# Attention and two gated layers on one core: sums of tile 0's up-weights made from its raw blocks, and the vector work of the weight preparation put into odd blocks

## The chip, the cores and the metric

The kernel runs on one core of a Trainium2 chip. A core has TensorE (PE in the profile), VectorE (DVE), ScalarE (ACT), GpSimd (POOL) and SyncE (SP), which here issues every DMA. The metric is the time of one execution on the device in microseconds; the kernel before took 1758.36 us, the median of 3 runs (1755.55 to 1759.67).

## The reference

Chunked attention over 8 x 8 heads of 576 positions, then two gated layers over the 4608 tokens, the second one with a row norm ahead of it:

```python
scores = scale * np.matmul(q_c, k_c.transpose(0, 1, 2, 4, 3))      # chunks of 64 positions
scores = scores - np.max(scores, axis=-1, keepdims=True)
attn = np.exp(scores)
attn = attn / (np.sum(attn, axis=-1, keepdims=True) + 1e-09)
out = np.matmul(attn, v_c)
...
g = x @ w_gate                                                     # 4608 x 512 by 512 x 1536
silu = g * (1.0 / (1.0 + np.exp(-g)))
x = (silu * (x @ w_val)) @ w_out                                   # 1536 x 512
...
xn = x / np.sqrt(np.mean(x * x, axis=-1, keepdims=True) + 1e-06) * rms_g
# and the same gated layer with the second set of weights on xn
```

## The kernel before

The 4608 tokens are 9 tiles of 512. Tile 0 goes through the first layer alone, and through the second layer alone at the very end. The other 8 tiles go in 4 pairs for each layer. A pair's products are made with 7 block products instead of 8, which need sums of blocks of the weights and of the inputs. Each fp32 value is split into a high part (ScalarE, a copy rounded to fp32r) and a low part (DVE or POOL, raw minus high), and each product runs in three passes of TensorE (high x high, high x low, low x high).

**Tile 0, layer 1** (called the odd phase in the code) has 12 blocks, f = 0 to 11. In block f, TensorE makes the gate product (`odd_up` into `up_a`), the scores of one later attention unit (`scores(UNITS + f)`, for f < 8), the value product (`up_e`), transposes of the unit before, the down product of block f - 1 and the weighted sum. The up weights of a block are loaded raw into one of 4 slots of `ow` (`load_odd_up`), split (`split_up_hi`, `split_up_lo` on DVE and POOL, the low part in place over the raw one) and stored to DRAM (`store_odd_up`) for the pairs.

**Weight preparation** ("preps"): the pairs also need the sums of blocks. `PREP` lists 108 pieces k; each is loaded into one of 4 buffers of `prep_raw`, summed by POOL in four subtractions that depend on each other (`sum_prep`, lines 1346 to 1352), split by ScalarE (`split_prep_hi`) and by DVE for even k or POOL for odd k (`split_prep_lo`), and stored (`store_prep`). The tables `ODD_PREP_AT` and `PREP_AT` say which piece is begun in which block.

**Pairs** have 12 blocks n = 12 q + f each, 96 in all, and in a block 7 steps i of one up product each, with a down product (`down`) of two blocks before behind most of them. Hidden values are joined for two blocks at a time: at an even block DVE makes the sums S1, S2 and the product 12, POOL makes S3 and S4, ScalarE splits all seven parts (`split_h_hi`) and DVE or POOL make the low parts (`split_h_lo`). TensorE takes them from step 2 of that even block on: 11, S1, S2, 12, S3 at steps 2 to 6, S4 and 22 at steps 0 and 1 of the next. At f = 9 to 11 of a pair POOL makes the sums of the next pair's inputs (`x_sum`, `split_x_lo`). Attention units of the next pair (q < 3) and the row norms (q > 2: `square` on POOL, `invert` and `normalize` on DVE) run beside the products, at places that `UNIT_AT` and `NORM_AT` set.

Every engine takes its instructions in the order in which they are written, one function per engine, and waits on semaphores. So one instruction that waits holds up all behind it on its engine. The loop of SyncE over tile 0's blocks is in this order before:

```python
store_odd_up(f)
if f and f + 3 < FC:
    load_odd_up(0, f + 3)
...
for k in ODD_PREP_AT[f]:
    load_prep(k)
if f + 1 < 2 * UNITS:
    load_qk(UNITS + f + 1)
    load_v(UNITS + f + 1)
if f:
    for k in ODD_PREP_AT[f - 1]:
        store_prep(k)
```

and ScalarE's in block f: gate activation, exponential, copy of the transposes, `odd_high(0, f)`, then `split_prep_hi(k)` for the pieces begun in this same block, then `keep_x(UNITS + f - 1)`, which empties the PSUM banks that the next scores write, then `split_up_hi(f + 2)`.

## Time and profile before

| | us |
|---|---|
| median of 3 runs | 1758.36 |
| the profiled execution | 1759.37 |
| its span, from the first to the last instruction | 1757.6 |
| of it outside the span | 1.8 |
| TensorE busy in the span | 1686.9 (96%) |
| VectorE busy | 1252.5 (71%) |
| ScalarE busy | 868.1 (49%) |
| GpSimd busy | 979.0 (56%) |
| packets of the DMA engines, share of 16 engines | 75.6% |

Busy time is the sum of the times in which an engine's instructions run. TensorE leaves 70.7 us of the span idle, and part of its busy time runs at the lower of two clocks. The stretch of tile 0 ends at 166 us; the pairs follow until about 1650 us, and tile 0 of the second layer ends the program.

### The profile page before, as it was taken

What the parts mean: (1) busy time and instruction counts of PE and PEld (TensorE: products, weight loads), DVE (VectorE), ACT (ScalarE), POOL (GpSimd) and SP (SyncE); (2) the same over time, 40 slices, a digit from 0 to 9 for tenths busy, and PEclk for the clock granted to TensorE, in tenths of its full rate; (3) what the DMA queues carried; (4) which work ended last, traced back from release to release, by engine and by line L of the source; (5) the groups of instructions that cost most, each with busy time, mean ns of one, the idle gap of its engine ahead of it and who ended that gap; (6) DMA issues with size and microseconds to landing.
All of it is one profiled execution on the core that took longest, in us unless ns stands there. A gap on an engine that the chain in (4) does not pass through costs nothing.

```text
span 1757.6 us, 26808 instructions
## 1 busy us (share of the span) xinstructions
PE 1686.9 (96%) x9379; PEld 1359.2 (77%) x9379; DVE 1252.5 (71%) x1680; ACT 868.1 (49%) x1435; POOL 979.0 (56%) x826
## 2 busy tenths in 40 slices
PE   7897999999999999999999999999999999999999
PEld 5676777777777778777877777787878787888787
DVE  5455677777768777778887878777877787766711
ACT  5664566547555667544544544443444344434311
POOL 3547666755458355776678676655565556533200
PEclk9998999999999999999999999999999999999999
DMA  7989899689987998789878987675567556655662
GB/s 281 353 314 322 297 321 299 223 283 333 304 265 241 328 299 285 245 309 316 269 243 299 330 282 236 221 252 189 189 222 252 188 189 207 242 189 189 232 228 85
DMA packets 265189, 454.76 MB, mean 259 GB/s; under 512 B 14560, under 2 KB 125152, under 8 KB 263904
## 3 DMA queue, kind: packets, MB, share of 16 engines
q1 hardware_dynamic: 265056, 453.04, 75.6%
q8 instruction: 76, 1.25, 0.3%
q14 instruction: 57, 0.47, 0.1%
HBM read 358.62 MB, written 94.37 MB: 258 GB/s over the span
## 4 chain that ended last, share of the span: by engine, by line
PE 54%; DVE 15%; issue 7%; DMA 2%; POOL 1%; SPq 0%; ACT 0%; DVEq 0%
PE up_b L682 13%; PE up_e L682 9%; PE up_a L682 8%; PE dn_b L713 7%; PE dn_e L713 5%; PE dn_a L713 5%; DVE acc L930 4%; DVE h_lo L914 4%; PE up_e L723 2%; DVE h_sum L898 2%; PE up_a L723 2%; DMA prep_raw<-wu_in 1%; DVE xraw L945 1%; DVE x_lo L871 1%; DVE kp L939 1%
## 5 line engine op out<-in xcount | busy, mean ns | idle before, releaser
L682 PE MATMUL up_b<-x_hi,wu 128*128 128x512 f32 x1152 | 404.0, 391 | 2.8 <-DVE h_even L881 2.0
L682 PE MATMUL up_e<-x_hi,wu 128*128 128x512 f32 x768 | 275.4, 399 | 2.0 <-POOL x_lo L1383 2.0
L682 PE MATMUL up_a<-x_hi,wu 128*128 128x512 f32 x768 | 267.7, 389 | 0.8 <-DMA wu<-wu_kept 0.8
L682 PEld LDWEIGHTS up_b<-x_hi,wu 128*128 128x128 f32 x1152 | 216.3, 188 | 53.1 <-DVE h_even L881 5.0
L713 PE MATMUL dn_b<-h_hi,wd 128*128 128x512 f32 x576 | 226.3, 393 | 6.8 <-DVE h_lo L914 6.5
L930 DVE TENSOR_TENSOR acc<-dn_b,acc 128x512 f32<-128x512 f32 x256 | 175.1, 684 | 72.2 <-PE dn_b L713 71.5
L682 PE MATMUL up_b<-x_lo,wu 128*128 128x512 f32 x576 | 224.5, 390 | 0.0
L1407 POOL TENSOR_TENSOR h_lo<-h_even,h_hi 128x512 fp32r<-128x512 f32 x48 | 65.0, 1353 | 262.7 <-ACT h_hi L1180 262.7
L930 DVE TENSOR_TENSOR acc<-dn_e,acc 128x512 f32<-128x512 f32 x176 | 120.3, 684 | 120.5 <-PE dn_e L713 120.4
L1388 POOL TENSOR_TENSOR h_even<-gate,h_even 128x512 f32<-128x512 f32 x96 | 140.0, 1467 | 74.0 <-DVE h_even L886 59.8
L682 PEld LDWEIGHTS up_e<-x_hi,wu 128*128 128x128 f32 x768 | 144.6, 188 | 35.0 <-issue 2.4
L713 PE MATMUL dn_e<-h_hi,wd 128*128 128x512 f32 x384 | 152.2, 396 | 18.9 <-DVE h_lo L914 18.6
L682 PEld LDWEIGHTS up_a<-x_hi,wu 128*128 128x128 f32 x768 | 144.1, 188 | 31.2 <-DMA wu<-wu_kept 1.2
L914 DVE TENSOR_TENSOR h_lo<-h_sum,h_hi 128x512 fp32r<-128x512 f32 x144 | 160.2, 1139 | 1.3 <-POOL h_sum L1401 1.3
L1163 ACT ACTIVATE gate<-up_b 128x512 f32<-128x512 f32 x96 | 57.4, 597 | 196.8 <-PE up_b L682 196.1
L682 PE MATMUL up_e<-x_lo,wu 128*128 128x512 f32 x384 | 150.3, 391 | 0.0
L1180 ACT ACTIVATE h_hi<-h_sum 128x512 fp32r<-128x512 f32 x192 | 120.3, 626 | 60.8 <-DVE h_sum L898 52.2
L713 PE MATMUL dn_a<-h_hi,wd 128*128 128x512 f32 x384 | 149.4, 389 | 0.0
L682 PE MATMUL up_a<-x_lo,wu 128*128 128x512 f32 x384 | 149.4, 389 | 0.0
L713 PEld LDWEIGHTS dn_b<-h_hi,wd 128*128 128x128 f32 x576 | 108.4, 188 | 35.7 <-issue 9.7
L1109 ACT ACTIVATE prep<-prep_raw 128x512 fp32r<-128x512 f32 x108 | 66.4, 626 | 127.6 <-POOL prep_raw L1352 79.6
L682 PEld LDWEIGHTS up_b<-x_lo,wu 128*128 128x128 f32 x576 | 108.3, 188 | 22.2
(239 smaller groups left out, 3670.6 us busy)
## 6 DMA issues: line engine op xcount, KB each, us to landing
wu<-wu_kept SPq DMA_DIRECT2D x96, 1024.0 KB, 6.1
wu<-wu_kept SPq DMA_DIRECT2D x96, 768.0 KB, 7.9
wd<-wd_kept SPq DMA_DIRECT2D x108, 512.0 KB, 5.4
wd<-wd_kept SPq DMA_DIRECT2D x96, 384.0 KB, 6.9
wu_kept<-prep SPq DMA_DIRECT2D x96, 256.0 KB, 2.9
prep_raw<-wu_in SPq DMA_DIRECT2D x72, 256.0 KB, 6.9
wu_kept<-ow SPq DMA_DIRECT2D x12, 1024.0 KB, 6.4
wd_kept<-prep SPq DMA_DIRECT2D x48, 256.0 KB, 2.9
```

Source lines behind the costliest of these rows:

```text
L682: mm = pe.matmul(up_ps[BANK_OF[i]][:, :], wu[:, slot, c, wp, W_AT[i], :], (x_hi, x_lo)[xp][:, i, c, :], start=OPENS[i] and c == 0 and z == ...
L713: mm = pe.matmul(dn_ps[BANK_OF[j]][:, :], wd[:, slot, wp, W_AT[j], :], (h_hi, h_lo)[hp][:, j, :], start=OPENS[j] and z == 0, stop=z == 2, ...
L723: mm = pe.matmul(to[:, :], ow[:, slot, k % 2, wp, BLOCK_AT[of], :], (x_hi, x_lo)[xp][:, xi, k % 2, :], start=k == 0 and z == 0, stop=k == ...
L871: dve.tensor_tensor(x_lo[:, j, :, :], of, x_hi[:, j, :, :].bitcast(fp32), ALU.subtract).then_inc(x_lo_dve, 1)
L898: dve.tensor_tensor(h_sum[:, 1, :], h_buf(2 * g, 0), h_buf(2 * g + 1, 0), ALU.add).then_inc(h_sum_dve, 1)
L914: dve.tensor_tensor(h_lo[:, j, :], of, h_hi[:, j, :].bitcast(fp32), ALU.subtract).then_inc(h_lo_dve, 1)
L930: dve.tensor_tensor(to, dn_ps[of][:, :], to, ALU.add).then_inc(acc_done, 1)
L1109: act.activation(hi, raw, ACT.Copy).then_inc(prep_hi, 1)
L1163: act.activation(gate[:, t, :], up_ps[t][:, :], ACT.Silu).then_inc(silu_done, 1)
L1180: act.activation(h_hi[:, j, :], of, ACT.Copy).then_inc(h_hi_done, 1)
L1388: pool.tensor_tensor(h_buf(n, t), gate[:, t, :], h_buf(n, t), ALU.mult).then_inc(h_pool, 1)
L1407: pool.tensor_tensor(h_lo[:, j, :], of, h_hi[:, j, :].bitcast(fp32), ALU.subtract).then_inc(h_lo_pool, 1)
```

## The change

- **Tile 0's up sums from its raw blocks.** All 24 up pieces of layer 1 are k = 0 to 23, two for each block. They are no longer loaded: POOL's new `sum_odd_up(f)` reads the raw blocks in `ow_raw` and writes the sums of both pieces into `prep_raw`, in four subtractions of twice the width. `split_up_lo` overwrites the raw blocks, so on both engines it now waits for these sums. `sum_odd_up(f + 2)` stands at the end of POOL's block f; ScalarE splits pieces 2f + 2 and 2f + 3 in block f, made in the block before.
- **Down pieces** of layer 1 (k = 24 to 35) all follow in the first pair's blocks 0 to 5; fewer pieces lie in blocks 6 to 11.
- **SyncE in tile 0**: the loads of q, k and v stand first in a block's turn, the stores of the sums last.
- **End of tile 0**: `x_sum` moves from blocks 9 and 10 to 10 and 11, ScalarE's splits of its results into block 11.
- **Layer 2's pieces**: four for each two blocks, begun at even blocks, with their low parts in the odd ones (`PREP_PERIODS`, `prep_steps`).
- **Low part 22** goes from DVE (step 6) to POOL (step 4); DVE's S4 goes behind the attention's `divide`.
- **Norms**: a table `NORM_STEPS` puts `invert` and `normalize` into blocks 5 and 9 instead of 3, 4 and 7, 8.

```diff
-NORM_AT = (10, 37)
+NORM_STEPS = {
+    "square": (((1, 3), (1, 5), (2, 3), (2, 4), (2, 5), (3, 1), (3, 1)), ((6, 2), (6, 3), (6, 4), (6, 5), (6, 5), (7, 1), (7, 1))),
...
+    "invert": (((5, 1), (5, 2), (5, 2), (5, 3)), ((9, 1), (9, 2), (9, 2), (9, 2))),
+    "normalize": (((5, 4), (5, 5), (5, 6), (5, 6)), ((9, 3), (9, 4), (9, 5), (9, 5))),
+}
-H_LO_DVE = {"S1": 1, "S2": 2, "12": 3, "S4": 4, "22": 5}
-H_LO_POOL = {"11": 1, "S3": 2}
+H_LO_DVE = {"S1": 1, "S2": 2, "12": 3, "S4": 4}
+H_LO_POOL = {"11": 1, "S3": 2, "22": 3}
...
+PREP = [p for f in range(FC) for p in up_sums(0, f)] + down_sums(0, *range(FC))
+FROM_ODD, ODD_LOADS = 2 * FC, (24, 25)
+PREP_PERIODS = [FC * q + f for q, fs in ((1, range(0, 10, 2)), (2, range(0, 10, 2)), (3, range(0, 10, 2)), (4, (2, 4, 6))) for f in fs]
...
+            at = ((1, None, 6, 8, 10), (1, 5, 7, 9, 11), (2, None, 8, 9, 11), (2, 8, 9, 10, 12))[nth]
...
 SyncE, tile 0
             for f in range(FC):
+                if f + 1 < 2 * UNITS:
+                    load_qk(UNITS + f + 1)
+                    load_v(UNITS + f + 1)
                 store_odd_up(f)
...
+                for k in (2 * f, 2 * f + 1):
+                    store_prep(k)
                 if f == FC - 1:
-                    load_down(DOWN_PAIRS)
-                for k in ODD_PREP_AT[f]:
-                    load_prep(k)
-                if f + 1 < 2 * UNITS:
-                    load_qk(UNITS + f + 1)
-                    load_v(UNITS + f + 1)
-                if f:
-                    for k in ODD_PREP_AT[f - 1]:
-                        store_prep(k)
+                    for k in ODD_LOADS:
+                        load_prep(k)
...
             def split_up_lo(f):
                 slot = f % ODD_RING
                 dve.wait_ge(wu_hi, f + 1)
+                dve.wait_ge(prep_sums, PREP_SUMS[2 * f])
...
 ScalarE, tile 0
                 odd_high(0, f)
-                for k in ODD_PREP_AT[f]:
-                    split_prep_hi(k)
+                if f + 1 < FC:
+                    for k in (2 * f + 2, 2 * f + 3):
+                        split_prep_hi(k)
...
 POOL
+            def sum_odd_up(f):
+                slot, b = f % ODD_RING, 2 * f % PREP_RING
+                of = lambda name: ow_raw[:, slot, :, 1, BLOCK_AT[name], :]
+                to = lambda name: prep_raw[:, b:b + 2, 1, BLOCK_AT[name], :]
+                pool.wait_ge(ow_loaded[slot], 16 * (f // ODD_RING + 1))
+                for k in (2 * f, 2 * f + 1):
+                    if k >= PREP_RING:
+                        pool.wait_ge(prep_stored[k % PREP_RING], PREP_STORED[k - PREP_RING])
+                pool.tensor_tensor(to("11"), of("12"), of("11"), ALU.subtract).then_inc(prep_sums, 2)
...
             for f in range(FC):
                 if f + 1 < FC:
                     split_up_lo(f + 1)
...
+                if f + 1 < FC:
+                    split_prep_lo(2 * f + 3)
+                if f + 2 < FC:
+                    sum_odd_up(f + 2)
-                for nth in {9: (1, 2), 10: (3, 4)}.get(f, ()):
+                for nth in {10: (1, 2), 11: (3, 4)}.get(f, ()):
                     x_sum(0, nth)
...
+                    if h_now and i == 4:
+                        split_h_lo(g, "22")
```

**POOL in block 1 of tile 0**, before. L1331 is `split_up_lo`, L1359 `split_prep_lo`, L1346 to L1352 the four steps of `sum_prep`.

```order
L1331 TENSOR_TENSOR ow<-ow_raw,ow 128x512
L1359 TENSOR_TENSOR prep<-prep_raw,prep 128x512
L1346 TENSOR_TENSOR prep_raw<-prep_raw 128x128
L1348 TENSOR_TENSOR prep_raw<-prep_raw 128x128
L1350 TENSOR_TENSOR prep_raw<-prep_raw 128x128
L1352 TENSOR_TENSOR prep_raw<-prep_raw 128x128
L1346 TENSOR_TENSOR prep_raw<-prep_raw 128x128
L1348 TENSOR_TENSOR prep_raw<-prep_raw 128x128
L1350 TENSOR_TENSOR prep_raw<-prep_raw 128x128
L1352 TENSOR_TENSOR prep_raw<-prep_raw 128x128
L1331 TENSOR_TENSOR ow<-ow_raw,ow 128x512
```

The same place now. L1355 is `split_up_lo`, L1398 `split_prep_lo`, L1386 to L1391 the new `sum_odd_up`.

```order
L1355 TENSOR_TENSOR ow<-ow_raw,ow 128x512
L1398 TENSOR_TENSOR prep<-prep_raw,prep 128x512 x2
L1386 TENSOR_TENSOR prep_raw<-ow_raw 128x2x128
L1387 TENSOR_TENSOR prep_raw<-ow_raw 128x2x128
L1389 TENSOR_TENSOR prep_raw<-ow_raw,prep_raw 128x2x128
L1391 TENSOR_TENSOR prep_raw<-ow_raw,prep_raw 128x2x128
L1355 TENSOR_TENSOR ow<-ow_raw,ow 128x512
```

Eight small subtractions on a loaded piece became four of double width on the block's own raw weights, two blocks ahead of their use.

**POOL at the end of tile 0**, before. L1369 to L1378 are the four `x_sum` steps, L1383 is `split_x_lo`, L1337 `split_down_lo`.

```order
L1369 TENSOR_TENSOR qv<-xraw 128x1024
L1372 TENSOR_TENSOR qv<-qv,xraw 128x1024
L1331 TENSOR_TENSOR ow<-ow_raw,ow 128x512
L1359 TENSOR_TENSOR prep<-prep_raw,prep 128x512
L1346 TENSOR_TENSOR prep_raw<-prep_raw 128x128
L1348 TENSOR_TENSOR prep_raw<-prep_raw 128x128
L1350 TENSOR_TENSOR prep_raw<-prep_raw 128x128
L1352 TENSOR_TENSOR prep_raw<-prep_raw 128x128
L1337 TENSOR_TENSOR wd<-wd_raw,wd 128x512
L1375 TENSOR_TENSOR xraw<-xraw 128x1024
L1378 TENSOR_TENSOR kp<-xraw,qv 128x1024
L1383 TENSOR_TENSOR x_lo<-qv,x_hi 128x1024
```

Now, where L1408 to L1417 are the `x_sum` steps and L1422 is `split_x_lo`:

```order
L1355 TENSOR_TENSOR ow<-ow_raw,ow 128x512
L1361 TENSOR_TENSOR wd<-wd_raw,wd 128x512
L1398 TENSOR_TENSOR prep<-prep_raw,prep 128x512
L1408 TENSOR_TENSOR qv<-xraw 128x1024
L1411 TENSOR_TENSOR qv<-qv,xraw 128x1024
L1414 TENSOR_TENSOR xraw<-xraw 128x1024
L1417 TENSOR_TENSOR kp<-xraw,qv 128x1024
L1422 TENSOR_TENSOR x_lo<-qv,x_hi 128x1024
```

The first two `x_sum` steps stood ahead of the low part of block 11's up weights (the first L1331 here) and now stand behind it (L1355); no sums of pieces are left among them.

**DVE at block 37 and the start of the even block 38** (pair 3), before. L898, L904 and L892 are S1, S2 and 12; L866 is `split_prep_lo`; L881 and L886 are the value sums of block 37, L930 gathers.

```order
L881 TENSOR_TENSOR h_odd<-up_b,h_odd 128x512
L930 TENSOR_TENSOR acc<-dn_b,acc 128x512
L886 TENSOR_TENSOR h_odd<-up_e,h_odd 128x512
L930 TENSOR_TENSOR acc<-dn_a,acc 128x512
L930 TENSOR_TENSOR acc<-dn_b,acc 128x512
L866 TENSOR_TENSOR prep<-prep_raw,prep 128x512
L898 TENSOR_TENSOR h_sum<-h_even,h_odd 128x512
L904 TENSOR_TENSOR h_sum<-h_sum,h_even 128x512
L892 TENSOR_TENSOR h_odd<-gate,h_odd 128x512
L930 TENSOR_TENSOR acc<-dn_e,acc 128x512
```

Now, where L915, L921 and L909 are S1, S2 and 12, L883 is `split_prep_lo`, L898 and L903 the value sums, L947 gathers:

```order
L883 TENSOR_TENSOR prep<-prep_raw,prep 128x512 x2
L947 TENSOR_TENSOR acc<-dn_e,acc 128x512
L898 TENSOR_TENSOR h_odd<-up_b,h_odd 128x512
L947 TENSOR_TENSOR acc<-dn_b,acc 128x512
L903 TENSOR_TENSOR h_odd<-up_e,h_odd 128x512
L947 TENSOR_TENSOR acc<-dn_a,acc 128x512
L947 TENSOR_TENSOR acc<-dn_b,acc 128x512
L915 TENSOR_TENSOR h_sum<-h_even,h_odd 128x512
L921 TENSOR_TENSOR h_sum<-h_sum,h_even 128x512
L909 TENSOR_TENSOR h_odd<-gate,h_odd 128x512
```

The low part of a piece that stood right ahead of S1 has gone; both of this period's stand together early in the odd block.

## Rows read from the trace of the kernel before

**Rows 1.** The page: busy time, its share of the span and instructions of each engine.

```profile
PE 1686.9 (96%) x9379; PEld 1359.2 (77%) x9379; DVE 1252.5 (71%) x1680; ACT 868.1 (49%) x1435; POOL 979.0 (56%) x826
```

**Rows 2.** Windows of tile 0: all of blocks 1 to 11, then blocks 2, 3, 8, 9.

```profile
core 0: us, PE busy (x) PEld busy (x) DVE busy (x) ACT busy (x) POOL busy (x), PEclk, DMA share, GB/s
33.50:166.10 132.60, 114.04 (x910) 89.58 (x909) 68.53 (x109) 74.98 (x114) 73.25 (x87) 0.94 0.94 329
...
43.70:59.60 15.90, 12.02 (x113) 9.32 (x105) 7.81 (x14) 9.23 (x14) 8.90 (x15) 0.89 1.04 373
59.60:69.90 10.30, 10.30 (x108) 8.08 (x104) 5.57 (x12) 6.64 (x11) 2.38 (x2) 1.00 1.02 330
...
120.50:132.20 11.70, 9.71 (x76) 7.52 (x72) 3.58 (x4) 6.13 (x10) 7.63 (x11) 1.00 0.51 191
132.20:140.50 8.30, 8.30 (x43) 6.87 (x37) 3.70 (x6) 3.88 (x7) 6.41 (x7) 1.00 0.98 350
```

**Rows 3.** Timeline in block 2 of tile 0: start, length, instruction, [idle before it <-releaser].

```profile
45.20 0.46 POOL L1346 TENSOR_TENSOR prep_raw<-prep_raw 128x128 f32<-128x128 f32 x1 [5.53 <-DMA prep_raw<-wu_in]
...
49.31 0.63 ACT L1109 ACTIVATE prep<-prep_raw 128x512 fp32r<-128x512 f32 x1 [1.38 <-POOL prep_raw L1352]
...
50.63 0.24 PE L608 MATMUL att<-kp,qv 64*64 64x64 f32 x1 [3.88 <-ACT xraw L1089]
```

**Rows 4.** Windows: ten busy microseconds of the DMA engines, and a stretch after a wait.

```profile
70.00:80.00 10.00, 6.12 (x52) 4.69 (x52) 2.41 (x6) 5.09 (x8) 5.89 (x10) 0.91 1.05 396
78.20:81.60 3.40, 3.40 (x9) 2.62 (x9) 3.40 (x6) 3.37 (x4) 3.40 (x3) 0.50 0.74 283
```

**Rows 5.** Lines of the first 200 us by shape, POOL: busy us, mean ns.

```profile
L1331 POOL TENSOR_TENSOR ow<-ow_raw,ow 128x512 fp32r<-128x512 f32 x12 | 16.8, 1402 | 23.4 <-ACT ow L1095 23.4
...
L1346 POOL TENSOR_TENSOR prep_raw<-prep_raw 128x128 f32<-128x128 f32 x19 | 10.1, 530 | 38.1 <-DMA prep_raw<-wu_in 33.2 <-DMA prep_raw<-wd_in 4.9
```

**Rows 6.** The page's DMA issues of the weight sums: count, KB each, us to landing.

```profile
wu_kept<-prep SPq DMA_DIRECT2D x96, 256.0 KB, 2.9
prep_raw<-wu_in SPq DMA_DIRECT2D x72, 256.0 KB, 6.9
```

**Rows 7.** Timeline of POOL and TensorE at the end of tile 0, blocks 10, 11.

```profile
151.23 2.68 POOL L1372 TENSOR_TENSOR qv<-qv,xraw 128x1024 f32<-128x1024 f32 x1
...
155.69 0.76 PE L723 MATMUL up_a<-x_hi,ow 128*128 128x512 f32 x1 [6.86 <-POOL ow L1331]
...
164.53 2.40 POOL L1378 TENSOR_TENSOR kp<-xraw,qv 128x1024 f32<-128x1024 f32 x1
166.90 2.80 POOL L1383 TENSOR_TENSOR x_lo<-qv,x_hi 128x1024 fp32r<-128x1024 f32 x1
...
169.85 0.47 PE L682 MATMUL up_e<-x_hi,wu 128*128 128x512 f32 x1 [2.04 <-POOL x_lo L1383]
```

**Rows 8.** Waits of TensorE from 200 us on: us in total, times, longest.

```profile
PE dn_e L713 <- DVE h_lo L914: 18.6, 20, 2.9
...
PE att L624 <- DVE qv L839: 3.6, 9, 0.6
```

**Rows 9.** Timeline at the change from the first pair to the second.

```profile
343.94 1.74 POOL L1359 TENSOR_TENSOR prep<-prep_raw,prep 128x512 fp32r<-128x512 f32 x1
...
359.43 2.27 POOL L1388 TENSOR_TENSOR h_odd<-gate,h_odd 128x512 f32<-128x512 f32 x1
...
366.93 0.47 PE L713 MATMUL dn_e<-h_hi,wd 128*128 128x512 f32 x1 [2.92 <-DVE h_lo L914]
```

**Rows 10.** Timeline at the start of the even block 38, in pair 3.

```profile
781.15 1.29 DVE L866 TENSOR_TENSOR prep<-prep_raw,prep 128x512 fp32r<-128x512 f32 x1 [1.26 <-ACT prep L1109]
782.37 1.78 DVE L898 TENSOR_TENSOR h_sum<-h_even,h_odd 128x512 f32<-128x512 f32 x1
...
787.59 0.47 PE L713 MATMUL dn_e<-h_hi,wd 128*128 128x512 f32 x1 [0.96 <-DVE h_lo L914]
```

**Rows 11.** VectorE's low parts of hidden sums: shortest, median and longest, ns.

```profile
L914 DVE TENSOR_TENSOR h_lo<-h_sum,h_hi x144: 673/861/2894, 199.8 to 1650.7; 128x512 fp32r<-128x512 f32 x144
```

More of the change, by code:

```diff
@@ L51 @@
 UNIT_AT = (1, 2, 3, 4, 5, 6, 7, 8)
-NORM_AT = (10, 37)
+NORM_STEPS = {
+    "square": (((1, 3), (1, 5), (2, 3), (2, 4), (2, 5), (3, 1), (3, 1)), ((6, 2), (6, 3), (6, 4), (6, 5), (6, 5), (7, 1), (7, 1))),
+    "high": (((3, 3),), ((7, 3),)), "low": (((3, 5),), ((7, 5),)), "sum": (((4, 2),), ((8, 2),)), "root": (((4, 6),), ((8, 6),)),
+    "invert": (((5, 1), (5, 2), (5, 2), (5, 3)), ((9, 1), (9, 2), (9, 2), (9, 2))),
+    "normalize": (((5, 4), (5, 5), (5, 6), (5, 6)), ((9, 3), (9, 4), (9, 5), (9, 5))),
+}
 X_LO_DVE = (0, 2, 4, 5)
@@ L318, in preps @@
         def preps(n, i, stage):
-            ks = []
-            for begin in (n - 2, n - 1, n):
-                for e, k in enumerate(PREP_AT.get(begin, ())):
-                    at = stage[PREP[k][4]]
-                    if at is not None and 7 * begin + at + e == 7 * n + i:
-                        ks.append(k)
-            return ks
+            return [k for k, steps in PREP_STEPS.items() if steps[stage] == 7 * n + i]
         def unit_steps(n, i, at):
@@ L341, in norms @@
             ms = [2 * (q - PAIRS + 1) + half for half in range(2 if q < ALL_PAIRS - 1 else 1)]
-            return [(m, half) for half, m in enumerate(ms) if NORM_AT[half] + at == 7 * f + i]
+            return [(m, half) for half, m in enumerate(ms) if NORM_STEPS[what][half][nth] == (f, i)]
         def down_step(n, i):
@@ L789, in _ @@
                         weighted(u)
-                    for m, _ in norms(n, i, 12):
+                    for m, _ in norms(n, i, "sum"):
                         row_squares(m)
@@ L964, in _ @@
                     divide(u - 1)
-            split_up_lo(0)
             for u in range(UNITS):
+                if u == 2:
+                    split_up_lo(0)
                 odd_x_low(u)
@@ L1014, in _ @@
                         divide(u)
+                    if h_now and i == 5:
+                        split_h_lo(g, "S4")
                     for k in preps(n, i, PREP_LO):
@@ L1017, in _ @@
                             split_prep_lo(k)
-                    for m, _ in norms(n, i, 9):
+                    for m, _ in norms(n, i, "low"):
                         sq_low(m)
                     for part in range(4):
-                        for m, _ in norms(n, i, 16 + part):
+                        for m, _ in norms(n, i, "invert", part):
                             invert(m, part)
                     for k in range(KC):
-                        for m, half in norms(n, i, 20 + k):
+                        for m, half in norms(n, i, "normalize", k):
                             normalize(m, half, k)
@@ L1288, in _ @@
                         split_prep_hi(k)
-                    for m, _ in norms(n, i, 8):
+                    for m, _ in norms(n, i, "high"):
                         sq_high(m)
@@ L1427, in _ @@
                 scale_probs(u)
-                if u == 1:
-                    split_up_lo(0)
+            sum_odd_up(0)
+            split_up_lo(0)
             split_down_lo(0)
+            sum_odd_up(1)
             for f in range(FC):
@@ L1452, in _ @@
                 for i in range(7):
+                    if (q, f, i) == (0, 0, 0):
+                        split_x_lo(0, 3)
+                    if f == 0 and i == (2 if q else 1):
+                        split_x_lo(q, 6)
                     if h_now and i == 0:
@@ L1470, in _ @@
                     for step in range(7):
-                        for m, half in norms(n, i, step):
+                        for m, half in norms(n, i, "square", step):
                             square(m, half, step)
```

97 lines of the change are left out of this document (53 added, 44 removed).

## The prediction

> **What bounds the kernel now.** I read the page first. TensorE is busy 96% of the span [rows 1], so what can be won is its idle time, 1757.6 - 1686.9 = 70.7 us, and the busy time that it spends at the lower clock. Then I cut the program into stretches and asked in each what TensorE waits for.
>
> In tile 0, blocks 1 to 11 take 132.6 us, of which TensorE is busy 114.0 [rows 2]. A block that does not wait takes 10.3 us with attention (block 3) and 8.3 without (block 9). Block 2, with the same work as block 3, takes 15.9 [rows 2]: 3.88 us is one wait, and the rest is mostly a stretch of 3.4 us behind each such wait in which the granted clock is 0.50, that is 1.2 GHz instead of 2.4 [rows 4]; with TensorE busy through it, it costs 1.7 us. The wait is named after ScalarE's `xraw`, but the chain behind it is longer [rows 3]: the copy that frees the banks for the scores stands behind `split_prep_hi`, which waits for POOL's sums, which began at 45.20 after 5.53 us of waiting for the DMA of a piece. TensorE goes on at 50.63. So the sums of weights, needed only by the pairs, stop tile 0. A second wait of 6.86 us is at block 11, where the low part of its up weights stands behind two `x_sum` steps on POOL, and a third of 2.04 us at the first pair, for `x_lo` of POOL [rows 7].
>
> From 200 us on TensorE waits less: 18.6 us before `dn_e` and some 15 us elsewhere [rows 8], 33.6 us in all if the idle times before its instructions are added up. Two patterns stand behind it. At the change of pairs POOL is late with the product that VectorE's S1 needs [rows 9]; and in even blocks VectorE makes a piece's low part, 1.29 us, right before S1, and TensorE then waits 0.96 us for S1's low part [rows 10].
>
> **Tile 0, the waits that go.** The pieces of block f + 1 are summed in POOL's block f - 1 and from weights that are already in SBUF, so ScalarE finds them ready. Without waits, blocks 1 to 11 take 10.2 + 6 x 10.35 + 9.7 + 3 x 8.3 = 106.9 us; block 1 is 10.2 because it lies at that in the trace, 9.7 is the busy time of block 8 [rows 2]. That is 132.6 - 106.9 = 25.7 us less, with the 6.86 us of block 11 and its slow stretch among them, since `x_sum` now stands behind `split_up_lo(11)`. TensorE would leave tile 0 at 166.1 - 25.7 = 140.4 us.
>
> **What POOL's new sums cost.** A subtraction of 128 columns takes 530 ns on average and one of 512 takes 1402 [rows 5]. One of 256 is in no row; between the two it should take some 0.8 us, and its bounds are 0.53 and 1.40. Four of them are 3.2 us a block, 2.1 to 5.6. With two low parts of 1.4 and half of a down split, POOL has 3.2 + 2.8 + 0.7 = 6.7 us of work in a block of 10.3, and 9.1 at the upper bound: it hides beside TensorE. At the start it doesn't quite: the chain of sums and stores of pieces 0 and 1 puts the low part of block 2's weights at about 44.4 us against a start of block 2 at 43.5. I charge 1 us.
>
> **What SyncE and the DMA engines cost.** A piece loaded and stored was 3 x 256 KB, and one summed in place is 2 x 256 KB [rows 6]. Blocks 1 to 11 had 15 such pieces, 11.8 MB; they now have 24, 12.6 MB with two loads of down pieces, and one `wd` load of 0.9 MB leaves. So the bytes stay: 329 GB/s x 132.6 us = 43.6 MB [rows 2]. At a share of 0.94 these engines were nearly full; at a share of 1.0 the same mix would run at 350 GB/s and take 124.6 us, to 158.1. At the 396 GB/s of the best ten microseconds [rows 4] it is 110 us, to 143.6. The last stores can trail behind tile 0, 3 to 4 MB or 10 us. Bounds for the end of tile 0 by this are 140.4 (TensorE alone) and 158.1. The order of SyncE helps: q, k and v are issued first, the stores of sums last, and a late store only holds a buffer of `prep_raw` that POOL needs 10 us later.
>
> The Trainium skill, "DMA: Bandwidth & Descriptors", section "Where 436 GB/s comes from", gives about 358 GB/s as what one core gets from HBM. By that figure the 43.6 MB would take 122 us, to 155.3; the trace doesn't hold to it, as it shows 396 GB/s over ten microseconds [rows 4].
>
> **The end of tile 0.** The first pair's step 1 needs `x_lo` part 1 from POOL. From the start of block 10 POOL must wait for ScalarE's high part of piece 23 (8.3 us after the block's start, as in block 9 of the trace), then 1.3 us for its low part, then four `x_sum` steps of 2.4 to 2.9 and the split of 2.80 [rows 7]: 8.3 + 1.3 + 13.1 = 22.7 us. Block 10 would begin at 140.4 - 16.6 = 123.8, so the split ends at 146.5, while TensorE could be there at 140.4 + 1.6 = 142.0. This wait grows from 2.04 to some 4.5 us; it and its slow stretch stay. Between POOL's 146.5 and the DMA bounds I take 150 us for the step that now runs at 169.85: 19.9 us less. With the 1 us of block 2: **19 us in tile 0**, bounds 8 and 24.
>
> **The pairs.** At the first change of pairs `dn_e` waits 2.92 us [rows 9], with a slow stretch of 1.7 behind it, and at the next three 1.5 each: 9.1 us. POOL there works without a gap, and the low part of a piece (1.74 us at 343.94) and four small sums lie in its queue ahead of the late product; no piece lies there now, 3.6 us. I take 7 of the 9.1. In pairs 3 and 4 some 13.6 us of waits come from even blocks in which VectorE has a piece's low part [rows 10] or the norm's steps among the seven hidden parts. Both move to odd blocks. But blocks 5 and 9 then hold 5.5 us of gathers and value sums, 8.5 of norm and 2.5 of pieces, 16.5 us on VectorE against 14.3 of TensorE, so some 2 us spill over; S1 can start 2.7 us late before TensorE notices. I take 6 of 13.6. The attention's `qv` waits, 3.6 + 0.9 us [rows 8], shrink where `divide` now precedes S4: 2 us. The low part 22 on POOL costs it 48 x 1.35 us at 56% load, and I charge 1 us for what waits for it there. Sum 7 + 6 + 2 - 1 = **14 us in the pairs**, bounds 0 and 24.
>
> A low part on VectorE takes 673 ns at best, 861 at the median and 2894 at worst [rows 11]; so VectorE is slowed beside something. The Trainium skill, "SBUF — State Buffer", section "SBUF: two separate sides", calls the port pair that VectorE and GpSimd share an exclusive lock, held for a whole instruction when VectorE reads two SBUF inputs. By that rule the 22 on POOL takes nothing off VectorE, which would stand still for the 1.35 us instead of working 0.86. None of the 14 us is counted from that move, so the sum would be the same, but it speaks for the lower half of the range.
>
> The sum: 19 + 14 = 33 us off the profiled execution's 1759.4 gives 1726.4. That execution lies 1.0 above the median of 3; I say **1726**.
>
> **The rivals.**
> - *The DMA engines hold tile 0.* For it: shares of 1.02 and 1.04 in blocks 2 and 3, and bytes that don't fall. Against: 396 GB/s, and stores that may trail. Then tile 0 ends at 158 us, 8 us earlier than before, and with 14 us of the pairs the time is 1759.4 - 22 = 1737.
> - *The pairs' waits only move*: POOL takes over 22 and fuller even blocks, and VectorE the norm in full odd blocks, by as much as they lose. Then 1759.4 - 19 = 1740.
> - *Everything comes*: 24 us in tile 0 and 24 in the pairs, 1711.
> - *Slower: the in-place sums become the path.* Low parts of block f + 2 wait for sums, these for a buffer, that for the stores of pieces 2f and 2f + 1, and these for SyncE. VectorE stands at `split_up_lo(f + 1)` and has the gate product, the softmax and the low part of h behind it, so one late sum stops all. The trip is 0.1 us into block f (low part of the odd piece), two stores landing 3 to 7 us later, 3.2 us of sums, 1.4 of low part. It is hidden up to two blocks, 20.7 us; I count 14.7 on POOL. It decides against the change when stores land more than 13 us after their issue, which a saturated queue that SyncE overfills could reach. With 1.5 us more in each of 12 blocks than the 11.8 now, and the pairs unchanged, it is 1759.4 + 18 = 1777.
> - *It does nothing that counts*: the waits in tile 0 turn out to be the DMA engines' in another name, 1757.
>
> **Chances.** Forecast (1717 to 1733) 0.58; DMA holds tile 0 0.13; pairs' waits only move 0.14; everything comes 0.08; slower 0.05; nothing 0.02. Range: 1711 to 1743 takes in all but the last two. A difference of 0.2%, 3.5 us, is about what a measurement of this kernel can tell from none. Faster by more than that 0.94, within it 0.02, slower 0.04.
>
> **What the profile of the changed kernel would show.** Right: no wait named after `xraw` in tile 0; POOL's first `prep_raw` step with no idle before it named after a DMA; block 11's first product without a wait for `ow`; the first pair's step 1 at 150 +- 5 us, behind `x_lo` of POOL; four waits of `dn_e` at changes of pairs under 1 us each; even blocks of pairs 3 and 4 without `dn_e` waits, odd ones perhaps with new ones. Wrong: waits of TensorE for `wu` or `ow` from a DMA in tile 0, a new wait for `up_b` behind POOL's 22, or a POOL sum of 256 columns far above 0.8 us.

## The result and the profile after

| | before | after |
|---|---|---|
| median us | 1757.9 (4 runs, 1755.6 to 1759.7) | 1740.6 (4 runs, 1739.6 to 1741.2) |
| ratio | 1 | 0.9902, 95% interval [0.9885, 0.9919] |
| profiled execution | 1759.4 | 1741.2 |
| TensorE is ready for the first pair's first step | 166.1 | 148.3 |
| its wait before step 1 | 2.04 | 8.47 |
| step 1 runs at | 169.85 | 158.54 |
| from there to the end | 1589.5 | 1582.6 |

The kernel is faster, by 17.3 us (1.0%) at the medians, where 32 were forecast. 1740.6 lies in the range of 1711 to 1743, but outside the band of 1717 to 1733 that had a chance of 0.58, and at the time of the rival by which the pairs' waits only move. The last two rows of the table share out the profiled execution's 18.2 us: 11.3 up to step 1 of the first pair, 6.9 behind it.

The page's busy times, against [rows 1]. TensorE's idle time fell by 7.7 us, from 70.7 to 63.0, and its busy time by 10.5, of which 5.1 lie in blocks 1 to 11 of tile 0:

```profile
PE 1676.4 (96%) x9379; PEld 1357.2 (78%) x9379; DVE 1188.5 (68%) x1632; ACT 863.5 (50%) x1435; POOL 1011.6 (58%) x826
```

The windows of tile 0 (blocks 1 to 11, then block 2, then the stretch behind its wait), against [rows 2]:

```profile
core 0: us, PE busy (x) PEld busy (x) DVE busy (x) ACT busy (x) POOL busy (x), PEclk, DMA share, GB/s
30.82:148.20 117.38, 108.93 (x909) 85.31 (x908) 70.53 (x111) 73.75 (x115) 78.07 (x68) 0.99 1.02 360
42.16:56.42 14.26, 10.40 (x105) 8.11 (x105) 6.70 (x11) 7.97 (x13) 6.43 (x7) 1.00 1.04 379
56.42:59.80 3.38, 3.38 (x10) 2.72 (x11) 3.28 (x8) 2.30 (x6) 2.15 (x2) 0.66 0.99 317
```

The eleven blocks take 117.4 us instead of 132.6, with 8.5 us of idle time instead of 18.6. The waits named after `xraw` are nearly gone (0.9 us in tile 0), but a new one stands ahead of block 3. The timeline of POOL and TensorE there, in the form of [rows 3]:

```profile
33.69 1.73 POOL L1398 TENSOR_TENSOR prep<-prep_raw,prep 128x512 fp32r<-128x512 f32 x1 [4.25 <-ACT prep L1124]
...
51.44 0.73 POOL L1386 TENSOR_TENSOR prep_raw<-ow_raw 128x256 f32<-128x256 f32 x1 [6.38 <-DMA wu_kept<-prep]
...
54.55 1.77 POOL L1355 TENSOR_TENSOR ow<-ow_raw,ow 128x512 fp32r<-128x512 f32 x1
...
56.42 0.47 PE L739 MATMUL up_a<-x_hi,ow 128*128 128x512 f32 x1 [3.86 <-issue]
```

and SyncE's queue (L454 and L443 store and load down weights, L474 stores sums):

```profile
37.23 2.36 SPq L454 DMA_DIRECT2D wd_kept<-wd  x2
39.64 3.29 SPq L443 DMA_DIRECT2D wd_raw<-wd_in  x2
42.97 3.79 SPq L474 DMA_DIRECT2D wu_kept<-prep  x4
```

TensorE is released when POOL's low part of block 3's weights ends (54.55 + 1.77 = 56.32). This follows the sums, and the sums waited 6.38 us for a buffer, that is for the stores of pieces 2 and 3. POOL had finished the low part of piece 3 at 35.42; the stores were issued from 42.97 on, behind those of the down weights. In all, POOL waits 21.2 us for stores ahead of its sums (line `L1386`, six times), and TensorE's waits of 0.71, 3.86, 1.10 and 0.91 us at blocks 2, 3, 5 and 7 all end with such a low part.

The end of tile 0, against [rows 7]:

```profile
142.88 1.36 POOL L1398 TENSOR_TENSOR prep<-prep_raw,prep 128x512 fp32r<-128x512 f32 x1 [1.23 <-ACT prep L1124]
144.20 3.38 POOL L1408 TENSOR_TENSOR qv<-xraw 128x1024 f32<-128x1024 f32 x1
...
152.32 2.80 POOL L1417 TENSOR_TENSOR kp<-xraw,qv 128x1024 f32<-128x1024 f32 x1
155.08 3.32 POOL L1422 TENSOR_TENSOR x_lo<-qv,x_hi 128x1024 fp32r<-128x1024 f32 x1
...
158.54 0.77 PE L698 MATMUL up_e<-x_hi,wu 128*128 128x512 f32 x1 [8.47 <-POOL x_lo L1422]
```

Block 11's first product no longer waits 6.86 us. The chain for `x_lo` took its place: it ends 8.47 us late.

Waits of TensorE from 200 us on, against [rows 8]:

```profile
PE dn_e L729 <- DVE h_lo L931: 21.5, 25, 2.4
PE dn_b L729 <- DVE h_lo L931: 5.6, 11, 0.5
```

`dn_e` waits 21.5 us instead of 18.6, at other places. The changes of pairs have 0.30 and 0.52 each instead of 2.92 and 1.5 [rows 9]. Pairs 3 and 4 (744 to 1136 us) leave TensorE idle 7.5 us instead of 17.1. But in pairs 1 to 3 stand eleven waits that were not there, of 0.93 us and more, each at step 0 of an odd block. One of them, on VectorE, POOL and TensorE (L855 is the last step of `divide`, L931 the low part of S4):

```profile
274.96 0.69 DVE L855 TENSOR_TENSOR q<-q,row_scale 128x512 f32<-128x512 f32 x1
275.57 1.78 DVE L931 TENSOR_TENSOR h_lo<-h_sum,h_hi 128x512 fp32r<-128x512 f32 x1
...
275.24 1.56 POOL L1427 TENSOR_TENSOR h_even<-gate,h_even 128x512 f32<-128x512 f32 x1 [0.59 <-ACT gate L1180]
...
277.50 0.47 PE L729 MATMUL dn_e<-h_hi,wd 128*128 128x512 f32 x1 [0.93 <-DVE h_lo L931]
```

And one wait that did not exist at all, in the first pair, for `divide` itself:

```profile
181.86 1.37 DVE L883 TENSOR_TENSOR prep<-prep_raw,prep 128x512 fp32r<-128x512 f32 x1 [1.56 <-ACT prep L1124]
...
184.46 1.16 DVE L850 TENSOR_SCALAR row_sum<-row_sum 128x8 f32<-128x8 f32 x1
...
185.89 1.47 DVE L855 TENSOR_TENSOR qv<-qv,row_scale 128x512 f32<-128x512 f32 x1
...
187.41 1.12 PE L640 MATMUL att<-ident,qv 128*128 128x128 f32 x4 [3.76 <-DVE qv L855]
```

From this I had two theories, which the experiments test: in tile 0 the trip of a buffer through stores and sums sets the pace, by SyncE's order and not by the DMA engines' rate; in the pairs S4 behind `divide` takes back what the other edits win.

### The profile page after: what moved, and what is told of

Its sections match the earlier page's. It is cut to its first block, busy times and chain, and to the rows that moved or that the text cites. A ratio compares the mean times of both kernels' runs of the same rounds, so it can differ in the third digit from the quotient of the medians.

```text
span 1739.4 us, 26853 instructions
## 1 busy us (share of the span) xinstructions
PE 1676.4 (96%) x9379; PEld 1357.2 (78%) x9379; DVE 1188.5 (68%) x1632; ACT 863.5 (50%) x1435; POOL 1011.6 (58%) x826
## 4 chain that ended last, share of the span: by engine, by line
PE 42%; DVE 6%; issue 2%; DVEq 0%; ACT 0%
PE up_b L698 10%; PE up_e L698 7%; PE up_a L698 7%; PE dn_b L729 6%; PE dn_a L729 4%; PE dn_e L729 4%; PE up_e L739 2%; PE up_a L739 2%; DVE h_lo L931 2%; DVE acc L947 2%; DVE h_sum L915 1%; DVE x_lo L888 1%; PE att L759 0%; PE dn_b L759 0%; PE dn_e L759 0%
## 5 line engine op out<-in xcount | busy, mean ns | idle before, releaser
L947 DVE TENSOR_TENSOR acc<-dn_b,acc 128x512 f32<-128x512 f32 x256 | 175.7, 686 | 99.6 <-PE dn_b L729 98.7
L947 DVE TENSOR_TENSOR acc<-dn_e,acc 128x512 f32<-128x512 f32 x176 | 120.9, 687 | 132.5 <-PE dn_e L729 132.1
L729 PE MATMUL dn_e<-h_hi,wd 128*128 128x512 f32 x384 | 151.6, 395 | 21.6 <-DVE h_lo L931 21.5
L931 DVE TENSOR_TENSOR h_lo<-h_sum,h_hi 128x512 fp32r<-128x512 f32 x144 | 159.1, 1131 | 2.9 <-ACT h_hi L1197 2.9
L1427 POOL TENSOR_TENSOR h_even<-gate,h_even 128x512 f32<-128x512 f32 x96 | 135.1, 1424 | 29.8 <-DVE h_even L903 23.3
L1446 POOL TENSOR_TENSOR h_lo<-h_sum,h_hi 128x512 fp32r<-128x512 f32 x48 | 77.1, 1606 | 82.0 <-ACT h_hi L1197 82.0
```

The source lines that it names most:

```text
L729: mm = pe.matmul(dn_ps[BANK_OF[j]][:, :], wd[:, slot, wp, W_AT[j], :], (h_hi, h_lo)[hp][:, j, :], start=OPENS[j] and z == 0, stop=z == 2, ...
L931: dve.tensor_tensor(h_lo[:, j, :], of, h_hi[:, j, :].bitcast(fp32), ALU.subtract).then_inc(h_lo_dve, 1)
L947: dve.tensor_tensor(to, dn_ps[of][:, :], to, ALU.add).then_inc(acc_done, 1)
L1427: pool.tensor_tensor(h_buf(n, t), gate[:, t, :], h_buf(n, t), ALU.mult).then_inc(h_pool, 1)
L1446: pool.tensor_tensor(h_lo[:, j, :], of, h_hi[:, j, :].bitcast(fp32), ALU.subtract).then_inc(h_lo_pool, 1)
```

## The experiments: the pairs

All times are medians, each against runs of the kernel before on the same chip. Those have medians of 1755.3 to 1757.9 us from one series to the next, so a difference of 1 to 2 us between two kernels of different series decides nothing.

| kernel | us | ratio to before, 95% interval |
|---|---|---|
| s4_back | 1729.1 | 0.9841 [0.9828, 0.9853] |
| t22_back | 1746.9 | 0.9944 [0.9929, 0.9960] |
| s4_t22 | 1735.4 | 0.9877 [0.9861, 0.9893] |
| norm_back | 1742.0 | 0.9911 [0.9895, 0.9926] |
| pieces_back | 1766.9 | 1.0051 [1.0038, 1.0064] |
| s4_pieces | 1750.8 | 0.9970 [0.9960, 0.9979] |
| tile0_only | 1754.4 | 0.9985 [0.9976, 0.9994] |

**s4_back.**

```diff
+                    if h_now and i == 5:
+                        split_h_lo(g, "S4")
                     for u in unit_steps(n, i, 1):
                         center(u)
                     for u in unit_steps(n, i, 5):
                         divide(u)
-                    if h_now and i == 5:
-                        split_h_lo(g, "S4")
```

> The changed kernel, with VectorE's low part of S4 ahead of center and divide again, as in the kernel before; nothing else. Theory: in the blocks with attention of the first three pairs TensorE waits for this low part before its first down product of the odd block's step 0 (2.23 and 2.44 us at 206 and 243 us, then 0.93 or more nine times), since divide and its slow product stand ahead of it. These waits go, TensorE's idle time in 166 to 744 us falls from 19.1 to about 9 us, the waits of 0.33 us for attention's qv come back, and the time is 1729 to 1733. Rival: VectorE is late there in any order, so the same microseconds appear as waits for qv, and the time stays at 1740.6 within 3.

1729.1, 11.5 us less than the changed kernel. The waits of TensorE from 200 us on:

```profile
PE dn_e L729 <- DVE h_lo L931: 7.4, 14, 1.9
...
PE att L640 <- DVE qv L855: 2.5, 3, 1.4
```

14.1 us of `dn_e` waits went, 2.8 of waits for `qv` and `q` came. The theory holds: this one edit of the change lost 11.5 us. Putting `divide` first saves four waits of 0.33 to 1.35 us and brings eleven of 0.93 to 2.44.

**t22_back and s4_t22.** The low part of 22 on VectorE at step 6 again, with S4 behind `divide` and ahead of it.

```diff
-H_LO_DVE = {"S1": 1, "S2": 2, "12": 3, "S4": 4}
-H_LO_POOL = {"11": 1, "S3": 2, "22": 3}
+H_LO_DVE = {"S1": 1, "S2": 2, "12": 3, "S4": 4, "22": 5}
+H_LO_POOL = {"11": 1, "S3": 2}
...
+                    if h_now and i == 6:
+                        split_h_lo(g, "22")
...
-                    if h_now and i == 4:
-                        split_h_lo(g, "22")
```

> The changed kernel with the low part of 22 on VectorE at step 6 again. Theory: this move was neutral, as no wait hangs on it: 1740.6 within 2. Rival 1: it relieves VectorE of 48 x 0.86 us where S1 is late, so undoing it costs 0.9 us at many even blocks, 1745 to 1760. Rival 2: the 22 on POOL (1.35 us) holds VectorE up beside it and delays POOL's product, so undoing it gains 3 to 8 us.

> The kernel s4_back with the low part of 22 on VectorE at step 6 again. Putting 22 back cost the changed kernel 6.3 us. Theory A: this price came from the blocks in which S4 stands behind divide (waits of 1.5 to 2.0 us at 437, 472, 636 and 704 us in place of 0.93), so with S4 ahead it is small: within 2 of 1729.1. Theory B: VectorE's work of step 6 pushes the sums of the next block, whatever stands before S4: 1733 to 1737.

1746.9 against 1740.6, and 1735.4 against 1729.1: the move to POOL gained 6.3 us in both settings. My theory of no effect was wrong, and so was the one that bound its worth to S4's place. Between t22_back and the changed kernel VectorE's busy time falls from 1241.4 to 1188.5 us and POOL's rises from 959.3 to 1011.6, so VectorE is in fact relieved. The waits for VectorE's `h_lo` and attention's `q` and `qv` account for part of the gain: `dn_e` 25.2 to 21.5 in the one setting, `dn_e` 9.9 to 7.4 and `qv` and `q` 5.0 to 2.8 in the other. Where the rest lies is not shown.

The prediction had taken nothing off VectorE for this move, by the Trainium skill, "SBUF — State Buffer", section "SBUF: two separate sides": under the exclusive lock that this section describes VectorE would stand still while POOL works. Two overlaps in the last section agree with that lock, but POOL can make the 22 where VectorE has little to do, as at 190.66 us in `three` (one of the two fastest kernels, below), when VectorE idles from 190.1 to 191.1.

**norm_back.**

```diff
-NORM_STEPS = {
...
+NORM_AT = (10, 37)
...
+NORM_STEPS = {what: tuple(tuple(divmod(at + a, 7) for a in after) for at in NORM_AT) for what, after in NORM_AFTER.items()}
```

> The changed kernel with the steps of the row norms at the steps of the kernel before (a table by the old NORM_AT), pieces left in odd blocks. Theory: of the 9.6 us of idle time of TensorE that pairs 3 and 4 (744 to 1136 us) lost, from 17.1 to 7.5, about half comes from the norm's place: the idle time rises to 11 to 14 us and the time to 1744 to 1748. Rival: the place of the norm is indifferent and the pieces' place did it all: 7.5 us stays and 1740.6 within 1.5.

1742.0 (1736.6 to 1746.4), which doesn't differ from 1740.6 by more than its spread. In pairs 3 and 4 (744 to 1136 us) TensorE idles 6.1 us against 7.5, where 11 to 14 were expected: two waits of 1.45 and 1.89 us for `h_lo` stand in place of several smaller ones. So the rival came, and with the pieces in odd blocks no effect of the norm's place can be told from noise.

**pieces_back and s4_pieces.** The pieces of layer 2 at the blocks and steps of before, with S4 behind `divide` and ahead of it.

```diff
-PREP_PERIODS = [FC * q + f for q, fs in ((1, range(0, 10, 2)), (2, range(0, 10, 2)), (3, range(0, 10, 2)), (4, (2, 4, 6))) for f in fs]
+PREP_PERIODS = [FC * q + f for q, fs in ((1, range(1, 10)), (2, range(1, 10)), (3, range(10)), (4, range(8))) for f in fs]
...
-            (m, nth), e = divmod(k - 36, 4), 0
+            m, e = divmod(k - 36, 2)
             n = PREP_PERIODS[m]
-            at = ((1, None, 6, 8, 10), (1, 5, 7, 9, 11), (2, None, 8, 9, 11), (2, 8, 9, 10, 12))[nth]
+            at = ((2, None, 5, 6, 7), (2, 8, 10, 11, 12))[e]
```

> The changed kernel with the pieces of layer 2 (k = 36 to 107) begun two a block at the blocks and steps of the kernel before, so that their low parts fall into even blocks too. The old place of the norms changed nothing (time behind step 1 of the first pair 1582.3 against 1582.6 us). Theory: the pieces' place is what took the waits out of the changes of pairs and of pairs 3 and 4; undoing it costs 7 to 12 us, 1748 to 1753, with waits of 0.96 us for h_lo in even blocks of pairs 3 and 4 and 1.5 or more at changes of pairs. Rival: these waits went for another reason (22 on POOL, S4's place), and the time stays at 1740.6 within 2.

> The changed kernel with S4 ahead of center and divide, and with the pieces of layer 2 at the blocks and steps of the kernel before; 22 stays on POOL. Pieces_back cost 26.3 us and s4_back gained 11.5. If the two are independent, this gives 1766.9 - 11.5 = 1755.4. Theory: they are not, since the waits of 1.74 us in pieces_back at 407, 442, 477, 512 us and on are S4's low part behind divide and the piece's low part together; eight such waits and two of 2.88 go: 1743 to 1750.

1766.9 and 1750.8. Putting the pieces back costs 26.3 us, far above the expected 7 to 12, and 21.7 with S4 ahead: 0.8 us above the expected 1743 to 1750 and below the 1755.4 of two independent edits. So the place of the pieces is the strongest edit of the change, as long as the other edits of the pairs stand beside it; no run has it alone. In pieces_back the wait of 0.93 is 1.74 us, eight times:

```profile
403.26 2.53 POOL L1427 TENSOR_TENSOR h_even<-gate,h_even 128x512 f32<-128x512 f32 x2
403.56 1.01 DVE L850 TENSOR_SCALAR row_sum<-row_sum 128x8 f32<-128x8 f32 x1
...
404.84 1.49 DVE L855 TENSOR_TENSOR qv<-qv,row_scale 128x512 f32<-128x512 f32 x1
...
406.26 0.94 DVE L931 TENSOR_TENSOR h_lo<-h_sum,h_hi 128x512 fp32r<-128x512 f32 x1
407.34 0.47 PE L729 MATMUL dn_e<-h_hi,wd 128*128 128x512 f32 x1 [1.74 <-DVE h_lo L931]
```

POOL's low part of a piece (402.00, 1.29 us) stands there ahead of its product, so that product lies under all of `divide`. These eight are 6.5 us. Two waits of 2.88 at changes of pairs come with it, and in pairs 3 and 4 two of 2.37 and 2.34 for ScalarE's copy of `up_b`, which the changed kernel doesn't have. In all, TensorE idles 20.7 us more than in the changed kernel, of which 17.2 are waits for `dn_e` and `up_b`, and is busy 5.9 us longer; the granted clock of ten-microsecond windows falls to 0.83 to 0.92 at 560, 770, 880 and 920 us, where it is 0.98 or more in the changed kernel.

**tile0_only.** All four edits of the pairs undone at once (the four diffs above together); tile 0 and the place of the down pieces stay new.

> The changed kernel with the pairs put back as far as tables do it: S4 ahead of center and divide, 22 on VectorE, pieces of layer 2 and norms at the steps of the kernel before. What stays of the change is tile 0 (and the down pieces of layer 1 in blocks 0 to 5 of the first pair). Theory: tile 0 gives 11.3 us to step 1 of the first pair, and the new wait of 3.77 us for qv at 187 us with its slow stretch gives some 5 us back, as the down pieces cause it: 1749 to 1753, against 1756.5 before. Rival: the wait belongs to the pairs' other edits, so tile 0 alone gives 1744 to 1747.

1754.4, 2.5 us below the kernel before. Step 1 of the first pair runs at 157.79, 12 us earlier than before, but from there to the end it takes 7.3 us more (1596.8 against 1589.5). The wait in block 1 is there, 3.76 us for `qv`, in a kernel whose pairs are otherwise the old ones; so it belongs to the down pieces of the first pair, as expected. Behind it TensorE runs at a granted clock of 0.50 for 6.5 us (186.53 to 193), which by my estimate costs half of that; with the wait it is 7.0 us, about the 7.3 that are given back. The time lies above the expected 1749 to 1753.

The medians chain into one account of the pairs:

| step | us | edit |
|---|---|---|
| 1754.4 to 1750.8 (tile0_only to s4_pieces) | -3.6 | 22 on POOL, norms in blocks 5 and 9 |
| 1750.8 to 1729.1 (to s4_back) | -21.7 | pieces of layer 2 |
| 1729.1 to 1740.6 (to the changed kernel) | +11.5 | S4 behind `divide` |
| sum | -13.8 | |

With the 2.5 us of tile0_only this is 16.3 of the 17.3; the last 1.0 is the difference between the medians of the kernel before in the two series. The worth of an edit depends on those around it: 22 on POOL gave 6.3 us with the pieces at their new place, and 22 and the norms together only 3.6 with them at the old one.

## The experiments: tile 0 and the first pair

| kernel | us | ratio to before, 95% interval |
|---|---|---|
| store_first | 1733.1 | 0.9865 [0.9852, 0.9877] |
| s4_and_store | 1723.0 | 0.9807 [0.9794, 0.9820] |
| three | 1719.0 | 0.9780 [0.9766, 0.9793] |
| four | 1718.5 | 0.9786 [0.9773, 0.9798] |
| small_sums | 1740.0 | 0.9905 [0.9891, 0.9918] |

**store_first.**

```diff
                 store_odd_up(f)
+                for k in (2 * f, 2 * f + 1):
+                    store_prep(k)
                 if f and f + 3 < FC:
                     load_odd_up(0, f + 3)
...
-                for k in (2 * f, 2 * f + 1):
-                    store_prep(k)
```

> The changed kernel with SyncE issuing the stores of pieces 2f and 2f + 1 right behind the store of block f's up weights, ahead of the load of raw up weights and of the store and loads of down weights; only SyncE's order in tile 0 changes. Theory: POOL's 21.2 us of idle time before the sums are waits for stores that stand ready 5 to 8 us in SyncE's queue. They fall below 8 us, TensorE's wait of 3.86 us at 56 us goes with its slow stretch, and the first pair's step 1 comes at 148 to 153 us instead of 158.5: time 1731 to 1736. Rival: the DMA engines are full, so the stores land as late as before and others land later: step 1 stays at 158.5 within 1.5 and the time at 1740.6 within 2, or TensorE waits for raw weights.

1733.1, and step 1 at 152.59. The view of line `L1386`, POOL's idle time ahead of the sums (us, times), and the windows of blocks 1 to 11 and of the one slow stretch:

```profile
its engine sat idle before it (us, times) until:
  DMA wu_kept<-prep: 3.5, 4
```

```profile
30.50:144.04 113.54, 109.69 (x910) 86.58 (x908) 69.76 (x111) 74.58 (x115) 77.40 (x69) 0.97 1.04 372
54.00:60.00 6.00, 5.40 (x42) 4.41 (x43) 4.05 (x6) 4.88 (x10) 2.85 (x4) 0.51 1.07 388
```

21.2 us of POOL's waits fell to 3.5 by the order of one queue, with the DMA engines as full as before (a share of 1.04), and step 1 comes 6 us earlier. That rules out the rival by which a full DMA path makes the order indifferent. The order has its price, since the down weights now come late; so one wait of 3.57 us and its slow stretch stay in tile 0, though at another place:

```profile
51.01 1.06 ACT L1116 ACTIVATE wd<-wd_raw 128x1024 fp32r<-128x1024 f32 x1 [5.29 <-DMA wd_raw<-wd_in]
...
54.60 0.37 PE L652 MATMUL att<-kp,qv 64*64 64x64 f32 x1 [3.57 <-ACT kp L1085]
```

**s4_and_store** has both diffs.

> Both single edits together: S4's low part ahead of center and divide, and the stores of pieces 2f and 2f + 1 behind the store of block f's up weights. Theory: they act at different places (pairs 1 to 3, tile 0), so their gains of 11.5 and 7.6 us add to the changed kernel's 1740.6: 1719 to 1724. Rival: a faster tile 0 meets the same late x_lo, or the pairs the same late VectorE, and one gain hides in the other: 1726 to 1729.

1723.0: 17.6 us of the 19.1 that the two gave one by one. They add.

**three** adds, on SyncE and POOL:

```diff
+                        sp.wait_ge(x_sums, 4 * (q + 1))
...
+                for nth in {10: (1, 2)}.get(f, ()):
+                    x_sum(0, nth)
                 if f + 1 < FC:
                     split_prep_lo(2 * f + 3)
                 if f + 2 < FC:
                     sum_odd_up(f + 2)
-                for nth in {10: (1, 2), 11: (3, 4)}.get(f, ()):
-                    x_sum(0, nth)
                 if f == FC - 1:
                     split_x_lo(0, 1)
+                for nth in {11: (3, 4)}.get(f, ()):
+                    x_sum(0, nth)
```

> s4_and_store, and in addition the end of tile 0 on POOL: x_sum 1 and 2 ahead of the low part of piece 23 in block 10, and the split of x_lo part 1 ahead of x_sum 3 and 4 (SyncE then waits for all four sums before it overwrites the buffers of q and v). Theory: TensorE's wait for x_lo part 1 (6.8 us in store_first) is POOL's chain of 5 steps, of which only 3 are needed. It falls below 1.5 us, but step 3 then waits some 3.5 us for part 3, which comes behind the other two sums: 3 us less than s4_and_store, some 1718, and the slow stretch gets shorter. Rival: the wait only moves to steps 3 to 5 in full, and the time equals that of s4_and_store within 1.5.

1719.0. The 6.8 us before step 1 are gone, and one wait is left at step 3:

```profile
155.32 0.47 PE L699 MATMUL up_a<-x_hi,wu 128*128 128x512 f32 x1 [3.46 <-POOL x_lo L1423]
```

This is the fastest of the kernels together with four: 2.2% below the kernel before, 21.6 us below the changed one.

**four.**

```diff
         elif k < 36:
             n, e = divmod(k - ODD_LOADS[1] - 1, 2)
-            at = (2, 8, 10, 11, 12)
+            at = (2, 8, 11, 12, 13)
```

> The kernel three, and in addition the down pieces of layer 1 begun in blocks 0 to 4 of the first pair get their high parts, low parts and stores one step later, so that VectorE's low part stands behind divide and not ahead of it. Theory: in block 1 VectorE idles 1.56 us for ScalarE's high part and then makes the low part (1.37 us, beside POOL's 1.73) ahead of divide; TensorE waits 3.77 us for qv, with a slow stretch behind it, and 0.91 and 1.36 us in blocks 3 and 5. These fall to 1 us or less together: 1712 to 1716 against 1719.0. Rival: divide is late by its own slowness beside POOL's small sums: within 1.5 of 1719.0.

1718.5, no gain over three and above the expected 1712 to 1716. The time is the rival's, its reason is not: the wait for `qv` fell from 3.77 to 0.89 us as expected, but the next thing was late:

```profile
175.44 0.66 PE L641 MATMUL att<-ident,qv 128*128 128x128 f32 x4 [0.89 <-DVE qv L856]
...
183.03 0.50 PE L730 MATMUL dn_a<-h_hi,wd 128*128 128x512 f32 x1 [3.36 <-DMA wd<-wd_kept]
```

These are the down weights of the pair's first block. Their load needs piece 24 in DRAM, and ahead of it SyncE waits 5.9 us for that store, to load the next piece. In the kernel before, the sums of these weights were stored in tile 0.

**small_sums.**

```diff
-                at = lambda of: prep_buf(k)[2][:, BLOCK_AT[of], :]
+                at = lambda of: prep_buf(k)[2][:, BLOCK_AT[of], 0:(8 if k < 36 else P)]
```

> The changed kernel with the sums of the twelve down pieces of layer 1, which now lie in the first pair, made over 8 columns instead of 128 (the rest of these sums is left out, so second layer inputs are wrong in value; loads, high parts, low parts, stores and all waits stay). It takes some 48 x 0.4 = 19 us of POOL's time out of blocks 0 to 5. Question: tile 0's edits alone brought step 1 of the first pair 12 us earlier but the end only 2.5; the rest is given back in the first pair. Theory: by these sums, since ScalarE's high part of a piece waits for them (VectorE idles 1.56 us ahead of the low part before divide at 181.9) and divide's product runs 1.48 us beside POOL instead of 0.69. The waits of 3.76, 2.23 and 2.44 us fall by 1 to 2 us each: 1734 to 1737. Rival: it is the order of the low part ahead of divide and the stores, not the sums: 1740.6 within 1.5.

1740.0, and the wait in block 1 is the same to 0.01 us, though each sum now takes 0.20 us instead of 0.46:

```profile
188.06 0.69 PE L640 MATMUL att<-ident,qv 128*128 128x128 f32 x4 [3.77 <-DVE qv L855]
```

My theory of the sums fell: they ended at 178.2 there, and ScalarE's high part still came at 181.86, behind the gate, the exponential and the high part of 11 in its own queue. What counts is the order of the low part and `divide` on VectorE, which four changed.

## Why the prediction was right and where it was wrong

Direction and range were right. The likeliest time, 1726 (the working gives 1726.4 - 1.0 = 1725.4), was 14.6 us too low, and the account shows where: the pairs gave 13.8 us where 14 were forecast, and **tile 0, with the down pieces in the first pair, gave 2.5 us where 19 were forecast**. Step 1 of the first pair came 8.5 us later than the 150 forecast, and 7.3 us went behind it. That the pairs' sum came out is luck, as the last point below shows. The rival with the time 1740 had tile 0 and the pairs the wrong way round; its mechanism did not occur.

- **Blocks without waits, 106.9 us.** Right as a floor. In store_first 113.5 - 3.6 (its one wait) - 5.4 x 0.49 (busy time of the slow stretch) = 107.3.
- **Sums of 256 columns, 0.8 us.** Right: 0.74 us at the median. That they hide beside TensorE was wrong, though not through their length.
- **"The order of SyncE helps: the stores of sums last, and a late store only holds a buffer that POOL needs 10 us later."** This step failed. I worked out the trip of a buffer for the rival in which the sums become the path, and left out of it what stands ahead of the stores in SyncE's turn: for odd blocks the store and the loads of down weights, 2.36 + 3.29 us of issue, then 3.79 for the four stores themselves. The stores of pieces 2 and 3 were issued 7.5 us after POOL had finished. The slower rival's mechanism was real, in half of the blocks, but did not add 18 us. Of the 25.7 us forecast 10.5 did not come (117.4 against 106.9), 8.5 of them idle time, and 6.6 of that are the four waits for low parts behind late sums.
- **The DMA engines.** 350 GB/s at full share and 43.6 MB were forecast; 360 GB/s and 42.3 MB were measured here, 372 GB/s in store_first, and tile 0 ended at 148.3, inside 140.4 to 158.1. In store_first the 42.2 MB ran at 372 GB/s with a share of 1.04, and tile 0 ended at 144.0, so by their share these engines were full throughout. The Trainium skill, "DMA: Bandwidth & Descriptors", section "Where 436 GB/s comes from", gives about 358 GB/s as a core's limit from HBM; the measured 372 over 113 us lie above it, and the measurement decides.
- **The end of tile 0, 22.7 us from the start of block 10, and step 1 at 150 +- 5.** Mis-sized: 27.2 us (131.20 to 158.40) and 158.54. The low part of piece 23 began 11.7 us into the block instead of 8.3, and the five steps took 14.2 instead of 13.1, as the first (3.38) and last (3.32) lie beside VectorE's splits of `x_lo`. The wait grew to 8.47 instead of 4.5.
- **No term for the down pieces.** I counted their bytes and not that they fall among the attention's steps in the first pair. One of their low parts stands ahead of `divide` in block 1; this wait and its slow stretch take back most of the 7.3 us that are lost of the 12 that tile 0 wins (tile0_only).
- **The pairs, 7 + 6 + 2 - 1.** The sum is right by luck, as its parts are not: too little for the pieces' place and for 22, and the wrong sign for S4. Changes of pairs: 9.1 us, slow stretch included, fell to 4 x 0.8 = 3.3, where 7 were to go and 5.8 did. Pairs 3 and 4: 9.6 us less idle time, 1.4 of it at their two changes of pairs, so 8.2 against 6. `divide` ahead of S4: I booked +2 and it is -11.5. I had looked at who waits for `divide` and not at who waits for what was moved behind it. The 22 on POOL: booked at -1, measured +6.3.

Of the signs that I named, these came: no `xraw` wait of weight, block 11 without its wait, the changes of pairs under 1 us, no wait for `up_b` behind POOL's 22. These did not: step 1 at 150, and a first sum without DMA idle time, where the stores took the place of the loads. The even blocks of pairs 3 and 4 still wait, 0.87 and 2.07 us at 870 and 901.
